# Turning the hidden activations of an expert layer on VectorE and through memory instead of on TensorE

## Chip, cores and metric

One NeuronCore of a Trainium2 chip runs the whole program. The metric is the time of one execution on the device, in microseconds (us).

## What is computed

Three layers in a row, all in float32, for 2 x 768 tokens of width 512. A retention layer (attention with decay) of 8 heads and a convolution layer come first; the change does not touch them. The third layer is a mixture of experts:

```
for each token s of batch b:
    e = argmax(x @ w_gate)  or the expert of the token before (local gate)
    p = softmax(x @ w_gate)
    h = max(x @ w1[e], 0)          # w1: 512 x 1024, 8 experts
    out = p[e] * (h @ w2[e])       # w2: 1024 x 512
```

## The kernel before

The tokens are sorted by expert on the chip and cut into blocks of 128 rows; each block belongs to one expert, and a table `tab` holds the first and last block of each. With these inputs 17 blocks run, numbered 0 to 16.

A product in this kernel is made from high and low parts: an operand is cast to a shorter float (ScalarE, the high part), the remainder is a subtraction (VectorE or GpSimd, the low part), and `three()` issues three TensorE matmuls, at L961 (high by low), L962 (low by high) and L963 (high by high). `wx` holds high and low parts of w1 and w2 for two experts (slots 0 and 1), `raw_w1` and `raw_w2` what SP's queue has loaded of them (L353, 1 MB a DMA, two for each of w1 and w2).

For a block g the steps are:
- `gather(g)` on GpSimd fetches its 128 rows of x; `turn_x` (L1214) turns them on TensorE in four 128x128 pieces; ScalarE's `x_hi` (L625) and VectorE's `x_lo` (L891) make the parts of `xT`.
- `through_w1` makes 24 matmuls into two PSUM banks (`psP1`), and adds 1 to `p1_done` after each bank. ScalarE's `relu` (L620) writes them to `hs`, tokens on the partitions.
- `turn_h` turns `hs` on TensorE in eight 128x128 pieces (L1262) into `psHT`; ScalarE's `h_hi` (L632) and VectorE's `h_lo` (L899) make the two parts of `hT`, in two halves each.
- `through_w2` makes 24 matmuls into `psO`; VectorE's `evac_out` (L905) scales them into `os`, and GpSimd's `scatter` (L449) writes the rows out.

TensorE's `step` interleaves two blocks, in this order:

```
through_w1(g + 1, slot_next)
turn_x(g + 2)
through_w2(g, e, slot)
turn_h(g + 1, True)
```

Each engine works through its own queue in order. Between the blocks of one expert it runs `plain(e)`, a loop over the blocks but the last. At the last block of an expert the other engines also prepare weights: ScalarE casts four pieces of w1 of expert e + 2 (`weights_hi(0, ...)`, L570), then `relu`, `x_hi`, then four pieces of w2 of expert e + 1, then `h_hi`. VectorE takes three low parts of w1 and the first two of w2 (L882), GpSimd the last of w1 and the last two of w2 (L426). `through_w2` waits for all four low parts of its w2 (`w2_lo`). SP loads w1 of expert e + 1 once the low parts of w1 before are done, and w2 of expert e once those of w2 before are done. The step from the last block of expert 6 to expert 7 and the blocks of expert 7 are written out separately.

Of the kernel before, what the change touches and what calls it, by code (L numbers as in the profile page):

```python
# [68 lines left out]
GF = P // WG  # L69
CV = 6  # L70


# [39 lines left out]
def build(nc, qkv, w_in, conv_w, w_out, w_out_t, w_gl, w_exp, decay_c, const_c, first_c, out):  # L112
    x2_rows = nc.dram_tensor("x2_rows", (T, DM), F32, kind="Internal").ap()
    x2_early = nc.dram_tensor("x2_early", (T - 2 * P, DM), F32, kind="Internal").ap()
    KB = 1024
    BASE = 16512
# [31 lines left out]
    xT = at("xT", [P, 2, KD, P], F32R, 128)  # L148
    hT = at("hT", [P, 2, KF, P], F32R, 132)
    hs = at("hs", [P, FF], F32, 140)  # L150
    os_ = at("os", [P, DM], F32, 194)

# [51 lines left out]
    with ctx:  # L204
# [79 lines left out]
        h_done = sem("h_done")  # L284
        ht_tr = sem("ht_tr")
        hT_hi, hT_done = sem("hT_hi"), sem("hT_done")
        p2_done = sem("p2_done")
# [16 lines left out]

        block = ctx.enter_context(nc.Block())

        def is_last(e):
# [211 lines left out]
        def _(act):  # L519
# [34 lines left out]
            act.wait_ge(small_in, 32)  # L554
            def weights_hi(w, e, slot):

                for n in range(4):
# [12 lines left out]
                    nc.scalar.copy(wx[:, slot, 0, c], raw).then_inc(wx_hi[w], 1)  # L570
# [56 lines left out]
            def h_hi(g, later):  # L627
                if later:
                    act.wait_ge(p2_done, g)
                for a in range(2):  # L630
                    act.wait_ge(ht_tr, 2 * g + a + 1)
                    nc.scalar.copy(hT[:, 0, 4 * a:4 * a + 4, :].rearrange("p k t -> p (k t)"),  # L632
                                   psHT[:, 512 * a:512 * a + 512]).then_inc(hT_hi, 1)

            def plain(e):

                first, last = block_range(act, e)
                with act.If(first < last):
                    with act.Fori(first, last) as g:
                        relu(g + 1, True)  # L640
                        x_hi(g + 2)
                        h_hi(g + 1, True)
                return last
# [10 lines left out]
            x_hi(1)  # L654
            h_hi(0, False)
            with act.Fori(0, E - 2, 2) as ee:
                for s in range(2):
# [4 lines left out]
                    weights_hi(0, e + 2, s)  # L662
                    relu(last + 1, True)
                    x_hi(last + 2)
                    weights_hi(1, e + 1, 1 - s)
                    h_hi(last + 1, True)
            last = plain(E - 2)
# [8 lines left out]
        def _(dve):  # L676
# [218 lines left out]
            def h_lo(g):  # L895
                for a in range(2):
                    hi, lo = (hT[:, w, 4 * a:4 * a + 4, :].rearrange("p k t -> p (k t)") for w in range(2))
                    dve.wait_ge(hT_hi, 2 * g + a + 1)
                    nc.vector.tensor_tensor(lo, psHT[:, 512 * a:512 * a + 512], hi.bitcast(F32),  # L899
                                            ALU.subtract).then_inc(hT_done, 1)  # L900

            def evac_out(g):
                dve.wait_ge(p2_done, g + 1)
                dve.wait_ge(scattered, 16 * g + 16)
                nc.vector.tensor_scalar(os_[:], psO, pslot[:, bass.ds(g, 1)], None, ALU.mult).then_inc(o_done, 1)  # L905

            def plain(e):

                first, last = block_range(dve, e)
                with dve.If(first < last):  # L910
                    with dve.Fori(first, last) as g:
                        x_lo(g + 2)
                        evac_out(g)
                        h_lo(g + 1)
                return last
# [13 lines left out]
            with dve.Fori(0, E - 2, 2) as ee:  # L929
                for s in range(2):  # L930
                    e = ee + s
                    last = plain(e)
                    weights_lo(0, e + 2, s, range(3))
                    x_lo(last + 2)
                    weights_lo(1, e + 1, 1 - s, range(2))
                    evac_out(last)
                    h_lo(last + 1)
            last = plain(E - 2)
# [9 lines left out]
        def _(pe):  # L948
# [293 lines left out]
            def through_w2(g, e, slot):  # L1242
# [21 lines left out]

            def step(g, e, slot, slot_next):

                through_w1(g + 1, slot_next)
                turn_x(g + 2)
                through_w2(g, e, slot)
                turn_h(g + 1, True)  # L1270

            def plain(e, slot):

                first, last = block_range(pe, e)
                with pe.If(first < last):
                    with pe.Fori(first, last) as g:
                        step(g, e, slot, slot)
                return last
# [26 lines left out]
            pe.wait_ge(w1_lo_dve, E)  # L1305
            step(last_block, E - 2, 0, 1)
            last_block = plain(E - 1, 1)
# [42 lines left out]
```

## Time and profile before

| | |
|---|---|
| median of 3 runs | 433.14 us (432.61 to 433.22) |
| profiled execution | 432.46 us, of which the span from first to last instruction is 430.7 us |
| TensorE (PE) busy | 413.1 us, 96% of the span |
| VectorE (DVE), ScalarE (ACT), GpSimd (POOL) busy | 223.1, 196.0 and 149.6 us |
| mean granted clock of TensorE | 0.991 of full speed |
| moved by DMA | 67.77 MB |

The expert layer with its products in blocks fills the span from about 209 us on. PE's busy time counts overlapping matmul records, so it says that the engine hardly waits and not that it is at its peak.

### The profile page before, as it was taken

The numbers are of one execution on the slowest core, as the hardware profiler recorded it, in microseconds if no ns is written. First come the engines' busy times: TensorE is split into PE (matmuls) and PEld (weight loads), VectorE is DVE, ScalarE is ACT, GpSimd is POOL, SyncE is SP. The second block draws the span as 40 slices with busy tenths as digits, with TensorE's granted clock in tenths as the row PEclk, the third lists the DMA queues.
The fourth block names the chain that finished last, engine by engine and source line by source line (L and its number), as shares of the span: only waits on it lengthen the run. The fifth ranks groups of instructions, "written<-read, shape, count | busy, mean of one in ns | idle before, by whom it ended". The sixth has DMA issues, their size and how long they took to land.

```text
span 430.7 us, 7239 instructions
## 1 busy us (share of the span) xinstructions
PE 413.1 (96%) x2641; PEld 349.0 (81%) x2642; DVE 223.1 (52%) x290; ACT 196.0 (46%) x276; POOL 149.6 (35%) x125
## 2 busy tenths in 40 slices
PE   7699999999999999999889999999999999999992
PEld 4588889987889987779778888888888888888862
DVE  4478837875002879389785422117642461726340
ACT  2244566862114666280435522128751472827440
POOL 3440884000000000015562821124882282653661
PEclk9999999999999999999999999999999999999997
DMA  8989900000321006742149391110479108366110
GB/s 299 414 336 372 420 22 2 0 2 0 148 97 49 2 0 258 328 148 97 50 157 419 132 410 52 49 50 24 173 278 414 67 25 330 128 229 235 36 33 9
DMA packets 15578, 67.77 MB, mean 157 GB/s; under 512 B 2559, under 2 KB 3583, under 8 KB 11200
## 3 DMA queue, kind: packets, MB, share of 16 engines
q1 hardware_dynamic: 12352, 58.88, 34.8%
q0 software_dynamic: 2912, 8.13, 5.8%
q8 instruction: 17, 0.28, 0.3%
q10 hardware_dynamic: 288, 0.41, 0.3%
q14 instruction: 9, 0.07, 0.1%
HBM read 58.49 MB, written 10.22 MB: 160 GB/s over the span
## 4 chain that ended last, share of the span: by engine, by line
PE 84%; DMA 5%; DVE 4%; ACT 2%; POOL 2%; SPq 1%; issue 1%; POOLq 0%; DVEq 0%
PE ps L961 24%; PE ps L963 23%; PE ps L962 23%; DMA kv<-qkv 5%; DVE wx L882 3%; PE ps L1262 3%; PE ps L1214 2%; PE ps L1012 1%; PE ps L1062 1%; PE ps L1009 1%; PE ps L991 1%; ACT wx L570 1%; POOL wx L426 1%; PE ps L975 1%; PE ps L1071 1%
## 5 line engine op out<-in xcount | busy, mean ns | idle before, releaser
L426 POOL TENSOR_TENSOR wx<-raw_w,wx 128x1024 fp32r<-128x1024 f32 x21 | 53.5, 2563 | 14.7 <-ACT wx L570 14.6
L961 PE MATMUL ps<-wx,xT 128*128 128x512 f32 x136 | 54.7, 402 | 2.4 <-DVE xT L891 1.5
L570 ACT CAST wx<-raw_w 128x1024 fp32r<-128x1024 f32 x56 | 54.8, 1057 | 1.9 <-issue 1.3
L961 PE MATMUL ps<-wx,hT 128*128 128x512 f32 x136 | 54.6, 401 | 0.7 <-POOL wx L426 0.7
L963 PE MATMUL ps<-wx,hT 128*128 128x512 f32 x136 | 53.1, 391 | 0.0
L963 PE MATMUL ps<-wx,xT 128*128 128x512 f32 x136 | 53.1, 391 | 0.0
L962 PE MATMUL ps<-wx,xT 128*128 128x512 f32 x136 | 53.0, 389 | 0.0
L962 PE MATMUL ps<-wx,hT 128*128 128x512 f32 x136 | 52.9, 389 | 0.0
L882 DVE TENSOR_TENSOR wx<-raw_w,wx 128x1024 fp32r<-128x1024 f32 x35 | 48.0, 1419 | 4.8 <-ACT wx L570 4.0
L632 ACT CAST hT<-ps 128x512 fp32r<-128x512 f32 x34 | 18.3, 590 | 57.1 <-PE ps L1262 57.1
L470 POOL TENSOR_TENSOR bk<-ge 128x240 f32<-128x240 f32 x1 | 0.6, 587 | 123.0 <-DVE ge L843 123.0
L961 PE MATMUL ps<-x,win 128*128 128x384 f32 x128 | 43.2, 337 | 0.0
L963 PE MATMUL ps<-x,win 128*128 128x384 f32 x128 | 42.8, 334 | 0.0
L962 PE MATMUL ps<-x,win 128*128 128x384 f32 x128 | 42.8, 334 | 0.0
L905 DVE TENSOR_SCALAR os<-ps,pslot 128x512 f32<-128x512 f32 x17 | 12.8, 751 | 57.1 <-PE ps L963 52.1
L620 ACT ACTIVATE hs<-ps 128x512 f32<-128x512 f32 x34 | 20.1, 597 | 46.1 <-PE ps L963 46.1
L961 PE MATMUL ps<-wout,hg 128*128 128x512 f32 (+1 forms) x104 | 40.1, 386 | 0.0
L891 DVE TENSOR_TENSOR xT<-ps,xT 128x512 fp32r<-128x512 f32 x17 | 11.7, 691 | 54.1 <-ACT xT L625 54.1
L962 PE MATMUL ps<-wout,hg 128*128 128x512 f32 (+1 forms) x104 | 38.9, 374 | 0.0
L963 PE MATMUL ps<-wout,hg 128*128 128x512 f32 (+1 forms) x104 | 38.9, 374 | 0.0
L750 DVE SCALAR_TENSOR_TENSOR cv<-hpad,cvw,cv 128x768 f32<-128x768 f32 x16 | 16.9, 1058 | 40.7 <-ACT cv L586 40.5
L449 POOL DMA_INDIRECT out<-os,snow x17 | 18.2, 1069 | 44.5 <-DVE os L905 32.9
(162 smaller groups left out, 813.3 us busy)
## 6 DMA issues: line engine op xcount, KB each, us to landing
raw_w<-w_exp SPq DMA_DIRECT2D x28, 1024.0 KB, 8.7
qk<-qkv SPq DMA_DIRECT2D x7, 768.0 KB, 7.4
kv<-qkv SPq DMA_DIRECT2D x6, 768.0 KB, 9.7
raw_first<-w_exp SPq DMA_DIRECT2D x4, 1024.0 KB, 8.1
x_rows<-x2n SPq DMA_DIRECT2D x12, 256.0 KB, 2.4
x_early<-x2n SPq DMA_DIRECT2D x10, 256.0 KB, 2.1
win_raw<-w_in SPq DMA_DIRECT2D x4, 512.0 KB, 8.9
woutT<-w_out_t SPq DMA_DIRECT2D x1, 2048.0 KB, 12.7
```

The costliest lines, as they stand in the source:

```text
L426: ins = nc.gpsimd.tensor_tensor(wx[:, slot, 1, c], raw, wx[:, slot, 0, c].bitcast(F32), ALU.subtract)
L449: nc.gpsimd.indirect_dma_start(out_rows, bass.IndirectOffsetOnAxis(snow[:, 0:1], 0), os_[:], None, bounds_check=T - 1, oob_is_err=False).t ...
L570: nc.scalar.copy(wx[:, slot, 0, c], raw).then_inc(wx_hi[w], 1)
L620: nc.scalar.activation(hs[:, 512 * a:512 * a + 512], psP1[:, 512 * a:512 * a + 512], ACT.Relu).then_inc(h_done, 1)
L632: nc.scalar.copy(hT[:, 0, 4 * a:4 * a + 4, :].rearrange("p k t -> p (k t)"), psHT[:, 512 * a:512 * a + 512]).then_inc(hT_hi, 1)
L750: nc.vector.scalar_tensor_tensor(c[:], hp[:, 0:S], cvw[:, f, 0:1], c[:], ALU.mult, ALU.add).then_inc(tap0, 1)
L882: ins = nc.vector.tensor_tensor(wx[:, slot, 1, c], raw, wx[:, slot, 0, c].bitcast(F32), ALU.subtract)
L905: nc.vector.tensor_scalar(os_[:], psO, pslot[:, bass.ds(g, 1)], None, ALU.mult).then_inc(o_done, 1)
L961: mm(o, lh, rl, start=first, stop=False)
L962: mm(o, ll, rh, start=False, stop=False)
L963: return mm(o, lh, rh, start=False, stop=last)
L1262: last = nc.tensor.transpose(psHT[:, P * k:P * k + P], hs[:, P * k:P * k + P], ident)
```

## The change

For the blocks of experts 0 to 6, other than block 0 and the first block of expert 7, `turn_h` on TensorE goes. In its place:
- VectorE's `turn_h` reads the two banks of `psP1` and writes `hs`, with each 32x32 square transposed (two instructions a block). It takes the place of ScalarE's `relu`, and stands in VectorE's queue ahead of `x_lo`.
- ScalarE's `turn_out` issues one DMA of `hs` (512 KB) to a buffer `h_rows` in memory; `turn_in` waits for it and issues four DMAs, each to 32 partitions of a new tile `hq`, in pieces of 1 KB. Together these put the features on the partitions.
- ScalarE's `hq_hi` makes the high part from `hq` with a ReLU, VectorE's `hq_lo` the low part with a maximum and a subtraction in one instruction.
- `hT` is laid out with the eight feature tiles innermost, so TensorE reads the 128 tokens of a tile at a step of 32 bytes. This holds for all blocks.
- At a change of expert ScalarE's w2 pieces are split: pieces 0 and 1 ahead of `turn_in`, 2 and 3 behind it.

```diff
-    hT = at("hT", [P, 2, KF, P], F32R, 132)
+    hT = at("hT", [P, 2, P, KF], F32R, 132)
     hs = at("hs", [P, FF], F32, 140)
-    os_ = at("os", [P, DM], F32, 194)
+    os_ = at("os", [P, DM], F32, 192)
+    hq = at("hq", [P, P, KF], F32, 194)
...
+        def half_h(w, a):
+            return hT[:, w, :, 4 * a:4 * a + 4]
+
+        def half_ps(a):
+            return psHT[:, 512 * a:512 * a + 512].rearrange("p (k t) -> p t k", t=P)
...
+            def turn_out(g):
+                act.wait_ge(h_done, 2 * g + 2)
+                act.dma_start(h_rows, hs[:]).then_inc(h_out, 16)
+
+            def turn_in(g):
+                act.wait_ge(h_out, 16 * g)
+                act.wait_ge(hT_done, 2 * g)
+                for c in range(P // TR):
+                    act.dma_start(hq[TR * c:TR * c + TR].rearrange("i (q j) k -> i q (j k)", j=TR),
+                                  h_rows[:, KF * TR * c:KF * TR * c + KF * TR].rearrange("(q i) n -> i q n", q=P // TR)
+                                  ).then_inc(h_in, 16)
+
+            def hq_hi(g):
+                act.wait_ge(h_in, 16 * (P // TR) * g)
+                act.sem_inc(ht_tr, 2)
+                act.wait_ge(p2_done, g)
+                for a in range(2):
+                    nc.scalar.activation(half_h(0, a), hq[:, :, 4 * a:4 * a + 4], ACT.Relu).then_inc(hT_hi, 1)
...
-                        relu(g + 1, True)
-                        x_hi(g + 2)
-                        h_hi(g + 1, True)
+                        if is_last(e):
+                            relu(g + 1, True)
+                            x_hi(g + 2)
+                            h_hi(g + 1, True)
+                        else:
+                            turn_out(g + 1)
+                            x_hi(g + 2)
+                            turn_in(g + 1)
+                            hq_hi(g + 1)
...
+            act.wait_ge(x2_stored[(TT - 1) % 3], 32 * (TT // 3) - 16)
...
                     weights_hi(0, e + 2, s)
-                    relu(last + 1, True)
+                    turn_out(last + 1)
                     x_hi(last + 2)
-                    weights_hi(1, e + 1, 1 - s)
-                    h_hi(last + 1, True)
+                    weights_hi(1, e + 1, 1 - s, (0, 1))
+                    turn_in(last + 1)
+                    weights_hi(1, e + 1, 1 - s, (2, 3))
+                    hq_hi(last + 1)
...
+            def turn_h(g):
+                dve.wait_ge(ht_tr, 2 * g)
+                for a in range(2):
+                    dve.wait_ge(p1_done, 2 * g + a + 1)
+                    nc.vector.transpose(
+                        hs[:].rearrange("t (c j k) -> t k c j", c=P // TR, k=KF)[:, 4 * a:4 * a + 4],
+                        psP1[:, 512 * a:512 * a + 512].rearrange("t (k c i) -> t k c i", c=P // TR, i=TR)
+                    ).then_inc(h_done, 1)
+
+            def hq_lo(g):
+                for a in range(2):
+                    hi, lo = half_h(0, a), half_h(1, a)
+                    dve.wait_ge(hT_hi, 2 * g + a + 1)
+                    nc.vector.scalar_tensor_tensor(lo, hq[:, :, 4 * a:4 * a + 4], 0.0, hi.bitcast(F32),
+                                                   ALU.max, ALU.subtract).then_inc(hT_done, 1)
...
                     weights_lo(0, e + 2, s, range(3))
+                    turn_h(last + 1)
                     x_lo(last + 2)
                     weights_lo(1, e + 1, 1 - s, range(2))
                     evac_out(last)
-                    h_lo(last + 1)
+                    hq_lo(last + 1)
...
-                    last = three(psO, hT[:, 0, k, :], hT[:, 1, k, :], wx[:, slot, 0, c], wx[:, slot, 1, c],
+                    last = three(psO, hT[:, 0, :, k], hT[:, 1, :, k], wx[:, slot, 0, c], wx[:, slot, 1, c],
...
-            def step(g, e, slot, slot_next):
+            def step(g, e, slot, slot_next, on_pe=False):
 
                 through_w1(g + 1, slot_next)
                 turn_x(g + 2)
                 through_w2(g, e, slot)
-                turn_h(g + 1, True)
+                if on_pe:
+                    turn_h(g + 1, True)
```

## Rows read from the trace of the kernel before

**Rows 1.** The page's first part: busy time and share of each engine.

```profile
PE 413.1 (96%) x2641; PEld 349.0 (81%) x2642; DVE 223.1 (52%) x290; ACT 196.0 (46%) x276; POOL 149.6 (35%) x125
```

**Rows 2.** Waits, 225 to 430 us: who waited for whom, us in total, times, longest.

```profile
ACT hT L632 <- PE ps L1262: 57.1, 15, 5.4
...
PE ps L961 <- POOL wx L426: 0.7, 1, 0.7
```

**Rows 3.** Chain of work in order of time: start, us, what.

```profile
291.30 0.88 PE ps L1262 x8
297.65 0.44 PE ps L1214 x4
303.56 0.88 PE ps L1262 x8
```

**Rows 4.** Costliest groups: L632 of the page, the others from 225 us on.

```profile
L632 ACT CAST hT<-ps 128x512 fp32r<-128x512 f32 x34 | 18.3, 590 | 57.1 <-PE ps L1262 57.1
...
L899 DVE TENSOR_TENSOR hT<-ps,hT 128x512 fp32r<-128x512 f32 x32 | 20.6, 685 | 2.4 <-ACT hT L632 1.8
L905 DVE TENSOR_SCALAR os<-ps,pslot 128x512 f32<-128x512 f32 x17 | 12.8, 751 | 57.1 <-PE ps L963 52.1 <-DMA out<-os,snow 5.0
```

**Rows 5.** Issues on ScalarE's queue (timeline, start, us); SP's 256 KB stores (L368).

```profile
0.80 0.45 ACTq L520 DMA_DIRECT2D con<-first_c  x1
...
L368 SPq DMA_DIRECT2D x_rows<-x2n x12: 320/433/657, 112.6 to 208.3; - x12
...
DMA to landing us min/median/max: 2.0/2.4/4.7
```

**Rows 6.** Timeline at changes of expert; the last row is of the chain.

```profile
231.47 3.90 ACT L570 CAST wx<-raw_w 128x1024 fp32r<-128x1024 f32 x4
...
292.78 3.90 ACT L570 CAST wx<-raw_w 128x1024 fp32r<-128x1024 f32 x4
...
390.86 3.91 ACT L570 CAST wx<-raw_w 128x1024 fp32r<-128x1024 f32 x4
...
293.88 3.50 DVE L882 TENSOR_TENSOR wx<-raw_w,wx 128x1024 fp32r<-128x1024 f32 x3
...
301.85 4.85 POOL L426 TENSOR_TENSOR wx<-raw_w,wx 128x1024 fp32r<-128x1024 f32 x2
...
310.35 0.23 PE ps L961
```

**Rows 7.** Issue to landing: weights 380 to 383 us, scatters at 281.0 and 381.3.

```profile
L353 SPq DMA_DIRECT2D raw_w<-w_exp x4: 333/338/532, 380.4 to 381.9; - x4
DMA to landing us min/median/max: 4.7/8.9/12.5
...
L449 POOL DMA_INDIRECT out<-os,snow x1: 1010/1010/1010, 281.0 to 281.0; - x1
DMA to landing us min/median/max: 2.8/2.8/2.8
...
L449 POOL DMA_INDIRECT out<-os,snow x1: 1014/1014/1014, 381.3 to 381.3; - x1
DMA to landing us min/median/max: 7.1/7.1/7.1
```

**Rows 8.** Weight loads: state (20-byte step), kv (packed), hT before; ns min/median/max or mean.

```profile
L1009 PEld LDWEIGHTS ps<-qs,state x160: 186/191/230, 10.6 to 54.1; 128*64 128x64 f32 x160
...
29.02 0.31 PEld L1009 LDWEIGHTS ps<-qs,state 128*64 128x64 f32 x4
...
L1012 PEld LDWEIGHTS ps<-probs,kv x192: 132/138/230, 10.2 to 54.4; 128*64 128x64 f32 x192
...
L963 PEld LDWEIGHTS ps<-wx,hT 128*128 128x128 f32 x135 | 25.3, 188 | 5.5
```

**Rows 9.** Stretches at the end: length, busy PE to POOL, granted clock, DMA share, GB/s.

```profile
425.00:427.00 2.00, 0.00 (x0) 0.00 (x0) 0.00 (x0) 0.00 (x0) 0.95 (x1) 0.76 0.05 13
427.00:430.70 3.70, 0.00 (x0) 0.00 (x0) 0.00 (x0) 0.00 (x0) 0.00 (x0) 0.50 0.00 0
```

More of the change, by code:

```diff
@@ L70 @@
 CV = 6
+TR = 32
 def constants():
@@ L114, in build @@
     x2_early = nc.dram_tensor("x2_early", (T - 2 * P, DM), F32, kind="Internal").ap()
+    h_rows = nc.dram_tensor("h_rows", (P, FF), F32, kind="Internal").ap()
     KB = 1024
@@ L285, in build @@
         ht_tr = sem("ht_tr")
+        h_out, h_in = sem("h_out"), sem("h_in")
         hT_hi, hT_done = sem("hT_hi"), sem("hT_done")
@@ L554, in _, with weights_hi @@
             act.wait_ge(small_in, 32)
-            def weights_hi(w, e, slot):
-                for n in range(4):
+            def weights_hi(w, e, slot, pieces=range(4)):
+                for n in pieces:
                     c = slice(4096 * w + 1024 * n, 4096 * w + 1024 * n + 1024)
@@ L631, in h_hi @@
                     act.wait_ge(ht_tr, 2 * g + a + 1)
-                    nc.scalar.copy(hT[:, 0, 4 * a:4 * a + 4, :].rearrange("p k t -> p (k t)"),
-                                   psHT[:, 512 * a:512 * a + 512]).then_inc(hT_hi, 1)
+                    nc.scalar.copy(half_h(0, a), half_ps(a)).then_inc(hT_hi, 1)
+            def turn_out(g):
[14 more added lines that the diff above has]
+                    nc.scalar.activation(half_h(0, a), hq[:, :, 4 * a:4 * a + 4], ACT.Relu).then_inc(hT_hi, 1)
             def plain(e):
@@ L896, in h_lo @@
                 for a in range(2):
-                    hi, lo = (hT[:, w, 4 * a:4 * a + 4, :].rearrange("p k t -> p (k t)") for w in range(2))
+                    hi, lo = half_h(0, a), half_h(1, a)
                     dve.wait_ge(hT_hi, 2 * g + a + 1)
-                    nc.vector.tensor_tensor(lo, psHT[:, 512 * a:512 * a + 512], hi.bitcast(F32),
+                    nc.vector.tensor_tensor(lo, half_ps(a), hi.bitcast(F32),
                                             ALU.subtract).then_inc(hT_done, 1)
@@ L905, in evac_out @@
                 nc.vector.tensor_scalar(os_[:], psO, pslot[:, bass.ds(g, 1)], None, ALU.mult).then_inc(o_done, 1)
+            def turn_h(g):
[8 more added lines that the diff above has]
+                for a in range(2):
+                    hi, lo = half_h(0, a), half_h(1, a)
+                    dve.wait_ge(hT_hi, 2 * g + a + 1)
+                    nc.vector.scalar_tensor_tensor(lo, hq[:, :, 4 * a:4 * a + 4], 0.0, hi.bitcast(F32),
+                                                   ALU.max, ALU.subtract).then_inc(hT_done, 1)
             def plain(e):
@@ L911, in plain @@
                     with dve.Fori(first, last) as g:
+                        if not is_last(e):
+                            turn_h(g + 1)
                         x_lo(g + 2)
                         evac_out(g)
-                        h_lo(g + 1)
+                        if is_last(e):
+                            h_lo(g + 1)
+                        else:
+                            hq_lo(g + 1)
                 return last
@@ L1276, in plain @@
                     with pe.Fori(first, last) as g:
-                        step(g, e, slot, slot)
+                        step(g, e, slot, slot, is_last(e))
                 return last
@@ L1305, in _ @@
             pe.wait_ge(w1_lo_dve, E)
-            step(last_block, E - 2, 0, 1)
+            step(last_block, E - 2, 0, 1, True)
             last_block = plain(E - 1, 1)
```

## The prediction

> **What bounds the kernel now.** I read the busy shares first. TensorE (PE) is busy for 96% of the span, the others for half of it or less [rows 1]; the reader is to see that only PE's work and PE's waits cost time. The waits of the expert stage, from 225 us on, confirm it. The long ones are of engines that wait for PE. The one wait that PE itself has there is 0.7 us, for GpSimd's low parts of the last w2 [rows 2]. The chain of work in order of time then gives the rhythm: from one group of eight turns of the hidden block (L1262) to the next, 291.30 to 303.56, is 12.26 us, and the eight turns hold 0.88 us of it on the chain [rows 3]. A gain has to come out of that 0.88 us; a loss comes from whatever makes PE wait.
>
> Seventeen blocks run: 34 casts by L632, two a block [rows 4]. Where ScalarE begins to cast w1 marks a change of expert: six times, first at 231.47 and last at 390.86 us [rows 6], with five, one, three, two and two periods between them. So experts 0 to 6 own blocks 0-1, 2-6, 7, 8-10, 11-12, 13-14 and 15, and expert 7 block 16. The changed code turns block 0 and block 16 on PE still, so 15 turns go.
>
> **Removed.** 15 turns by 0.88 us: 13.2 us at most. ScalarE's two ReLUs of a block go as well; they lie in its idle time, since it is busy for 46% of the span, and bring nothing.
>
> **Added, in a plain quiet block.** I count from 0, the end of the block's w1 product. PE then turns x (0.44), runs w2 of the block before (5.5), w1 of the next block (5.5) and turns x again, and wants this block's hT at 0.44 + 5.48 + 5.47 + 0.44 = 11.8 us; the new period is 12.26 - 0.88 = 11.38 us. What hT needs now:
> - VectorE's transposes of 512 columns out of PSUM. No row shows one. The nearest, of other VectorE work on 512 PSUM columns, take 685 to 751 ns [rows 4]; I take 0.75, with 0.5 and 1.4 (twice the rate and half of it) as bounds. The second ends at 0.8.
> - The trip out, 512 KB. Issue on ScalarE's queue holds it for 0.45 us and more, on SP's for 0.32 and more [rows 5]. 256 KB stores land 2.0 to 2.4 us after issue [rows 5], and a further 256 KB at the 0.3 MB a us of a weight burst (4.2 MB in 14 us, [rows 7]) adds 0.9: I take 2.9. Landed at 3.7.
> - The trip back in four DMAs, 0.45 us of the queue each: the last is issued at 5.05 and lands about 2.2 later, at 7.3. Pieces of 1 KB occur in no load here; 1.8 to 4 us is the bound.
> - ScalarE's high part (0.59) and VectorE's low part (0.69): first half at 8.6, second at 9.3.
>
> That is 3.2 us before PE wants it, so a quiet plain block keeps its 0.88 us. The margin is the point. The loop through VectorE's queue (transpose, out, in, low part, next transpose) has no slack beyond it. The new wait for x2's stores lies long behind those stores and costs nothing; SP's and GpSimd's queues get nothing new.
>
> **Added, at a change of expert.** ScalarE must also cast eight pieces of weights, 3.9 us for four, and GpSimd needs 4.85 us for the last two low parts of w2 [rows 6]. Today those end at 306.70 and PE wants them at 310.35: 3.6 us to spare. Now four things go in ahead of them. Zero is the end of w1 for the old expert's last block. Its hT is cast by 8.4 and not earlier, since the trip is slower than PE's turn. Then w1's four casts run 8.4 to 12.3 and VectorE's three low parts to 13.0; behind them in VectorE's queue stand the transposes, to 14.5 (PE wants the PSUM banks at 17.3, so no stall there). The trip out lands at 17.4; ScalarE casts x and w2's first two pieces until 17.6, issues four DMAs until 19.4, and only then casts pieces 2 and 3, until 21.4. GpSimd starts at 20.4 and ends at 25.3. PE wants w2 at 11.38 + 11.82 = 23.2: a stall of 2.1 us where none was. Six changes: 12.6 us. With issues at 0.1 us and trips at the low bound it is nothing; with transposes of 1.4 us and trips of 4 us it is 5 us each.
>
> **Added, in the weight bursts.** GpSimd's last low part releases SP, which issues 4 MB at once; those land over 13 to 14 us (380.4 to 381.9 + 12.5) [rows 7]. The next block's trip starts at just that time, 25.0 against 25.3. The same scatter of 256 KB lands after 2.8 us in a quiet stretch and after 7.1 in a burst [rows 7]. I charge 4.3 us to each of the two trips: hT is ready 8.6 us later, against 3.2 us of margin and the 0.7 that the stall before gave: 4.7 us of stall. Bounds: 0, if the queues share by bytes (0.52 MB at that 0.3 MB a us, 1.7 us a trip, 3.4 in all against 3.9); about 8, if each of the 512 pieces waits behind a weight packet, since then the trip ends with the burst. Six blocks lie in bursts (1, 3, 8, 9, 12, 14): 28 us, 0 to 48.
>
> The Trainium skill's page "DMA: Bandwidth & Descriptors", section "Queues, rings and completion order", says that a DMA engine goes round the queues packet by packet. By that, pieces of 1 KB beside weight rows of 8 KB get a ninth of the engine and the return trip lasts as long as the burst, so the six stalls would be 8 us each, 48 and not 28. The slower scatter agrees in sign; no row has 1 KB pieces in a burst.
>
> **Knock-on.** Three changes of expert (last blocks 7, 12, 14) come right behind such a stall. There PE and the casts start from the same late hT: ScalarE's head start of 3.4 us (8.4 against 11.8) is gone, and the stall grows by about 3 us. Three times: 9 us.
>
> **Sum.** -13.2 + 12.6 + 28 + 9 = +36.4 us. The profiled execution took 432.46 us (span 430.7 and 1.8 around it), the median of the runs is 0.7 above it: 433.1 + 36.4 is 469.5, say 470.
>
> **Rivals.**
> - *The weights of w2 load slower.* hT is now read by PE at a step of 32 bytes. Loads of 64 columns at a step of 20 bytes take 191 ns, packed ones 138, and w2's loads of 128 columns 188 under a matmul pitch of 227 [rows 8]. Scaled, 188 + 2 x 53 = 294 ns: if the record's length is what counts, each of 24 matmuls in 17 blocks grows by 67 ns, 27 us, of which about half hides in the stalls: 480 to 495. Against it: there four such loads lie in 0.31 us [rows 8], so they follow each other faster than their records are long. The Trainium skill's page "Advanced Engine Details and Errata", section "SBUF Cachelines", says that reads pay when each falls in another 16-byte line; a step of 32 bytes does, and the trace's 191 against 138 agrees. Chance 0.13.
> - *The bursts cost nothing, the changes of expert do.* Byte-wise sharing adds the 3.4 us worked out above to a chain with 3.9 of margin. Then -13.2 + 12.6 gives about 433, to 445 with stalls of 4 us. Chance 0.14, of which 0.03 is no change.
> - *Faster.* If the trips are quick (issue 0.1, 2.2 out, 2.0 in), w2's last low part is ready at 22.5, before the 23.2, and the bursts fit in the margin: 13.2 us are kept, or 420 to 432. It decides at trips and issues some 2.1 us shorter than mine, in all the changes at once. The 0.45 us on ScalarE's own queue and the 7.1 us scatter speak against it. Chance 0.10.
> - *PE's clock falls too.* PE does nothing after its last matmul at 423, and the granted clock reads 0.76 from 425 to 427 and 0.50 (1.2 GHz) after that [rows 9]. A stall of 6 to 8 us could do the same, and matmuls after it would take twice the 0.23 us for some us: up to 2 us a stall, 12 in all. It is the top of the range, not a case of its own.
>
> **How the numbers follow.** The forecast (stalls at changes of expert and in bursts) has 0.63: from 445 (low ends of the burst charge) to 500 (48 + 12.6 + 9 + 12 - 13.2 = 68). The strided loads have 0.13, cheap bursts 0.14, faster 0.10. A range of 438 to 503 leaves out the faster case, the lower third of the cheap bursts and 0.05 above. What a measurement can tell from no change is 0.2%, 0.9 us: faster 0.10, same 0.03, slower 0.87.
>
> **What the profile would show.** Right: PE waits by name for the low parts of hT and of wx, busy share of PE down to about 88%; L1262 with 16 records; quiet plain blocks at 11.4 us and blocks in bursts at 15 to 20; landing of the return trip near 2.2 us when quiet and 6 or more in bursts. Wrong: w2's pitch above 0.227 us (the first rival); an issue on ScalarE's queue near 0.1 us or landings that do not grow in bursts (the second and third); transposes far from 0.75 us.

## The result and the profile after

The changed kernel takes 507.72 us (median of 4 runs, 507.3 to 508.29), the kernel before 432.88 in the same session: a ratio of 1.174, with a 95% interval of 1.171 to 1.177. That is 74.8 us more, where 37 were forecast; it lies 4.7 us above the top of the range.

Busy shares (the page's first part), then the chain that ended last, by engine and by line:

```profile
PE 431.2 (85%) x2520; PEld 370.8 (73%) x2522; DVE 267.2 (53%) x320; ACT 181.7 (36%) x246; POOL 150.8 (30%) x125
...
PE 41%; DMA 26%; DVE 12%; ACT 6%; issue 6%; ACTq 4%; DVEq 2%; SPq 1%; POOL 1%; POOLq 0%
DMA h_rows<-hs 12%; PE ps L1023 12%; PE ps L1024 11%; PE ps L1025 11%; DMA hq<-h_rows 10%; DVE wx L922 5%; DVE hs L951 5%; DMA kv<-qkv 4%; ACT wx L580 4%; ACTq L654 3%; ACT hT L664 2%; DVE hT L960 2%; PE ps L1074 1%; PE ps L1124 1%; PE ps L1071 1%
```

PE fell from 96% [rows 1] to 85%, and 22% of the span is now chain inside the two trips through memory. (In this kernel `three()` is at L1023 to L1025, the ReLU of `hq` at L664, the low part at L960, the transposes at L951, the store of h at L647, its loads at L654, SP's weight loads at L363.)

Waits from 225 to 505 us: who for whom, us in total, times, longest.

```profile
ACT hT L664 <- DMA hq<-h_rows: 106.5, 15, 17.5
PE ps L1023 <- DVE hT L960: 48.4, 10, 9.5
PE ps L1023 <- POOL wx L436: 4.9, 1, 4.9
PE ps L1023 <- DVE xT L931: 3.1, 2, 2.5
```

ScalarE waited for PE for 57.1 us [rows 2]; now it waits for memory, and PE waits ten times for hT. GpSimd's low parts of w2, which the prediction made the late ones at a change of expert, are named once here (in the run without bursts below, four times).

Groups from 225 us on, shapes apart (x, busy us, mean ns, idle time before and for whom):

```profile
L951 DVE STREAM_TRANSPOSE hs<-ps 128x512 f32<-128x512 f32 x30 | 32.2, 1143 | 1.6 <-PE ps L1025 1.6
L960 DVE SCALAR_TENSOR_TENSOR hT<-hq,hT 128x512 fp32r<-128x512 f32 x30 | 31.4, 1087 | 79.4 <-ACT hT L664 79.4
L664 ACT ACTIVATE hT<-hq 128x512 fp32r<-128x512 f32 x30 | 17.3, 623 | 106.5 <-DMA hq<-h_rows 106.5
L1025 PEld LDWEIGHTS ps<-wx,hT 128*128 128x128 f32 x136 | 45.0, 331 | 2.9
```

The transposes take 1.14 us and not 0.75; the loads of hT take 331 ns where they took 188 [rows 8]; the low part averages 1.09 us though a quiet one (block 5) takes 0.69.

The same two trips, in a quiet block (5) and in one that meets a weight burst (9); ScalarE's timeline (start, us, engine, line, idle time before):

```profile
299.75 0.35 ACTq L647 DMA_DIRECT2D h_rows<-hs  x1
302.43 1.90 ACTq L654 DMA_DIRECT2D hq<-h_rows  x4
307.10 1.17 ACT L664 ACTIVATE hT<-hq 128x512 fp32r<-128x512 f32 x2 [6.30 <-DMA hq<-h_rows]
...
362.85 0.35 ACTq L647 DMA_DIRECT2D h_rows<-hs  x1
372.86 2.35 ACTq L654 DMA_DIRECT2D hq<-h_rows  x4
378.33 1.15 ACT L664 ACTIVATE hT<-hq 128x512 fp32r<-128x512 f32 x2 [14.43 <-DMA hq<-h_rows]
```

The loads are issued as soon as the store has landed: 2.68 us after its issue in the quiet block, 10.0 us in the other. The chain of work says the same of block 9, in order of time, from its transposes to those of block 10:

```profile
360.77 2.06 DVE hs L951 x2
...
362.85 9.98 DMA h_rows<-hs
...
374.68 3.54 DMA hq<-h_rows
...
378.33 0.64 ACT hT L664
...
378.99 0.57 DVE hT L960
...
380.20 1.12 DVE hs L951
```

This loop (transposes, store, loads, high part, low part, next transposes) takes 19.4 us with no wait for PE in it: it sets the pace here. In quiet blocks PE sets it, but the loop is close behind. Ahead of block 5's second transpose VectorE waited 1.16 us for PE, and ahead of block 6's 0.39:

```profile
298.58 1.14 DVE L951 STREAM_TRANSPOSE hs<-ps 128x512 f32<-128x512 f32 x1 [1.16 <-PE ps L1025]
```

SP's burst was issued at 360.5 to 362.5, and its last megabyte landed 12.6 us later:

```profile
L363 SPq DMA_DIRECT2D raw_w<-w_exp x4: 327/332/333, 360.5 to 362.5; - x4
...
DMA to landing us min/median/max: 4.7/7.8/12.6
```

So this store, issued last, ended some 2 us before the burst did. Block 1's ended 8 us before it: its burst is of 6 MB (issued at 221.7 to 225.5, last landing at 244.2). The stores of blocks 1, 3, 8, 9, 12 and 14 took 9.5, 9.3, 6.4, 10.0, 9.9 and 9.8 us; the other nine 2.65 to 2.68. A quiet block's period, from store to store (299.75 to 311.71), is 11.96 us, against 12.26 before [rows 3]; from the start of one w2 to that of the next, quiet blocks take 11.88 to 11.93.

### The profile page after: what moved, and what is told of

It reads as the page before. It is cut to its first block, busy times and chain, and to the rows that moved or that the text cites. A ratio compares the mean times of both kernels' runs of the same rounds, so it can differ in the third digit from the quotient of the medians.

```text
span 505.5 us, 7058 instructions
## 1 busy us (share of the span) xinstructions
PE 431.2 (85%) x2520; PEld 370.8 (73%) x2522; DVE 267.2 (53%) x320; ACT 181.7 (36%) x246; POOL 150.8 (30%) x125
## 4 chain that ended last, share of the span: by engine, by line
PE 41%; DMA 26%; DVE 12%; ACT 6%; issue 6%; ACTq 4%; DVEq 2%; SPq 1%; POOL 1%; POOLq 0%
DMA h_rows<-hs 12%; PE ps L1023 12%; PE ps L1024 11%; PE ps L1025 11%; DMA hq<-h_rows 10%; DVE wx L922 5%; DVE hs L951 5%; DMA kv<-qkv 4%; ACT wx L580 4%; ACTq L654 3%; ACT hT L664 2%; DVE hT L960 2%; PE ps L1074 1%; PE ps L1124 1%; PE ps L1071 1%
## 5 line engine op out<-in xcount | busy, mean ns | idle before, releaser
L1023 PE MATMUL ps<-wx,hT 128*128 128x512 f32 x136 | 66.4, 488 | 53.4 <-DVE hT L960 48.4
L1023 PEld LDWEIGHTS ps<-wx,hT 128*128 128x128 f32 x136 | 44.7, 329 | 59.2 <-DVE hT L960 50.7
L436 POOL TENSOR_TENSOR wx<-raw_w,wx 128x1024 fp32r<-128x1024 f32 x21 | 52.4, 2509 | 73.8 <-ACT wx L580 73.7
L960 DVE SCALAR_TENSOR_TENSOR hT<-hq,hT 128x512 fp32r<-128x512 f32 x30 | 31.4, 1087 | 79.4 <-ACT hT L664 79.4
L1024 PE MATMUL ps<-wx,hT 128*128 128x512 f32 x136 | 62.1, 457 | 0.0
L1025 PE MATMUL ps<-wx,hT 128*128 128x512 f32 x136 | 61.6, 453 | 0.0
L1023 PE MATMUL ps<-wx,xT 128*128 128x512 f32 x136 | 54.2, 399 | 5.6 <-DVE xT L931 4.8
L664 ACT ACTIVATE hT<-hq 128x512 fp32r<-128x512 f32 x30 | 17.3, 623 | 106.5 <-DMA hq<-h_rows 106.5
L1025 PE MATMUL ps<-wx,xT 128*128 128x512 f32 x136 | 53.7, 395 | 0.0
L922 DVE TENSOR_TENSOR wx<-raw_w,wx 128x1024 fp32r<-128x1024 f32 x35 | 49.6, 1465 | 2.9 <-ACT wx L580 2.9
L1025 PEld LDWEIGHTS ps<-wx,hT 128*128 128x128 f32 x136 | 45.0, 331 | 2.9
L1024 PEld LDWEIGHTS ps<-wx,hT 128*128 128x128 f32 x136 | 45.1, 332 | 2.5
L1023 PE MATMUL ps<-x,win 128*128 128x384 f32 x128 | 43.2, 337 | 0.0
L1025 PE MATMUL ps<-x,win 128*128 128x384 f32 x128 | 42.8, 334 | 0.0
L1023 PE MATMUL ps<-wout,hg 128*128 128x512 f32 (+1 forms) x104 | 40.1, 386 | 0.0
L1025 PE MATMUL ps<-wout,hg 128*128 128x512 f32 (+1 forms) x104 | 38.9, 374 | 0.0
L945 DVE TENSOR_SCALAR os<-ps,pslot 128x512 f32<-128x512 f32 x17 | 12.7, 748 | 47.5 <-PE ps L1025 30.4
```

Of the source, the lines that this page charges most:

```text
L436: ins = nc.gpsimd.tensor_tensor(wx[:, slot, 1, c], raw, wx[:, slot, 0, c].bitcast(F32), ALU.subtract)
L664: nc.scalar.activation(half_h(0, a), hq[:, :, 4 * a:4 * a + 4], ACT.Relu).then_inc(hT_hi, 1)
L922: ins = nc.vector.tensor_tensor(wx[:, slot, 1, c], raw, wx[:, slot, 0, c].bitcast(F32), ALU.subtract)
L960: nc.vector.scalar_tensor_tensor(lo, hq[:, :, 4 * a:4 * a + 4], 0.0, hi.bitcast(F32), ALU.max, ALU.subtract).then_inc(hT_done, 1)
L1023: mm(o, lh, rl, start=first, stop=False)
L1024: mm(o, ll, rh, start=False, stop=False)
```

## The experiments

All ratios are against the kernel before, run on the same chip. "A trip" is the store of h with its four loads.

**The stride by itself.** The kernel before, with only the layout of hT changed:

```diff
-    hT = at("hT", [P, 2, KF, P], F32R, 132)
+    hT = at("hT", [P, 2, P, KF], F32R, 132)
...
-                    last = three(psO, hT[:, 0, k, :], hT[:, 1, k, :], ...
+                    last = three(psO, hT[:, 0, :, k], hT[:, 1, :, k], ...
```

> The kernel before (TensorE still turns every block) with one thing of the change: hT laid out so that TensorE reads it at a step of 32 bytes, and the two halves written there from PSUM. Theory 'loads': the changed kernel's trace has w2's matmuls 0.245 us apart at full clock where they were 0.227, so 24 x 17 x 0.018 = 7.3 us slower, about 440 us; weight loads of 330 ns against 188. Theory 'trip' (the way through memory is all that costs): within 1 us of 433. The page's rule on cache lines only says slower.

440.65 us, ratio 1.019 (1.013 to 1.026): 7.9 us more than the kernel before beside it (432.75). Weight loads of hT, and w2's matmuls in the timeline:

```profile
L968 PEld LDWEIGHTS ps<-wx,hT 128*128 128x128 f32 x136 | 45.0, 331 | 0.0
...
301.45 0.41 PE L967 MATMUL ps<-wx,hT 128*128 128x512 f32 x1
301.70 0.41 PE L968 MATMUL ps<-wx,hT 128*128 128x512 f32 x1
```

A load's record grew by 143 ns, the distance between matmuls only from 0.227 to 0.245 us: 0.018 x 24 x 17 is 7.3 us. Loads overlap, so the length of the record is not their price. From w2 to w2 each block takes 12.77 us here, 12.26 before.

**The stride undone.** The changed kernel with hT packed; the two casts read `hq` at the step instead:

```diff
-    hT = at("hT", [P, 2, P, KF], F32R, 132)
+    hT = at("hT", [P, 2, KF, P], F32R, 132)
...
-   nc.scalar.activation(half_h(0, a), hq[:, :, 4 * a:4 * a + 4], ACT.Relu)
+   nc.scalar.activation(half_h(0, a), hq[:, :, 4 * a:4 * a + 4].rearrange("p t k -> p k t"), ACT.Relu)
```

> The changed kernel with hT packed again (tokens innermost); ScalarE and VectorE read hq at a step of 32 bytes and write hT packed. Theory 'loads' adds its share everywhere: 500 us or a little less, w2 at 0.227 us a matmul. Theory 'trip': TensorE waits for the trip anyway, so only blocks in quiet stretches and the end gain, 2 to 4 us: 504 to 506. If the casts with a step cost more than packed ones, the rival is 508 or more.

515.95 us, ratio 1.191 (1.187 to 1.196), slower still. The same groups as above:

```profile
L960 DVE SCALAR_TENSOR_TENSOR hT<-hq,hT 128x512 fp32r<-128x512 f32 x30 | 41.6, 1421 | 87.5 <-ACT hT L664 87.5
L664 ACT ACTIVATE hT<-hq 128x512 fp32r<-128x512 f32 x30 | 32.6, 1135 | 101.8 <-DMA hq<-h_rows 101.8
```

A ScalarE read at a step of 32 bytes costs 1135 ns instead of 623, and these casts are on the path. Even quiet blocks lose then: their stores come 12.7 and 13.2 us apart. Of the two places tried for the stride, TensorE is the cheaper.

**No bursts.** SP's loads behind the first four (4 of the first burst's 6 MB) bring only 64 of each 2048 columns. So most weights stay those of earlier experts, while every instruction is as it was. It was done to the changed kernel and to the one before:

```diff
-                    sp.dma_start(area[:, 2048 * a:2048 * a + 2048],
+                    sp.dma_start(area[:, 2048 * a:2048 * a + n],
...
+            both(1, 0, 2048)
+            both(2, 1, 64)
+            with sp.Fori(3, E - 2, 2) as ee:
```

> The changed kernel without the weight bursts: from the third load on, SP moves 64 columns of each 2048 (the numbers of the later experts are wrong, the instructions the same). Left in: the first load of 6 MB. Theory 'trip in bursts': five stores of h land after 2.7 us and not 9.7, 35 us, the loads back give 1 to 2 us each, and the clock no longer falls: 455 to 465 us. Theory 'order at a change of expert' (casts of w2 behind the trip) or 'VectorE's own added work': the time stays above 490.

> The kernel before with the same small weight loads, as the measure for the run above. All theories: TensorE sets the pace with or without the bursts, so 431 to 433.5 us.

Changed: 465.56 us, ratio 1.075 (1.069 to 1.081). Before: 432.42, ratio 0.998 (0.994 to 1.002). Without the later bursts the changed kernel gains 42 us and the one before nothing. Block 9's trip in this run:

```profile
343.12 0.35 ACTq L651 DMA_DIRECT2D h_rows<-hs  x1
...
346.02 1.81 ACTq L658 DMA_DIRECT2D hq<-h_rows  x4
```

2.9 us out, where it was 10.0. Only block 1, whose burst was left in but for its last third, still has a store of 9.5 us, and the next block's store follows 21.8 us later. 33 us of the loss remain. PE's waits from 225 us on:

```profile
PE ps L1027 <- POOL wx L440: 11.6, 4, 3.0
...
PE ps L1027 <- DVE hT L964: 10.9, 3, 5.1
```

One of these is block 1's (5.14 us). The other six are those of the six changes of expert, 2.80 to 2.98 us each and 17.3 in all, four of them for GpSimd's low part of w2.

**Is it the trip's own size?** The store cut to 64 of 1024 columns (256-byte rows), each load to 32 rows of 256 bytes. The low part and w2's product then work on partly empty data.

```diff
-                act.dma_start(h_rows, hs[:]).then_inc(h_out, 16)
+                act.dma_start(h_rows[:, 0:64], hs[:, 0:64]).then_inc(h_out, 16)
```

> The changed kernel with the trip cut to 64 columns of h: the store is still 128 rows, of 256 bytes and not 4 KB; the four loads back are 32 rows each of 256 bytes (what comes back is mostly zeros from a clearing of hq that costs VectorE about 1 us at the start; the product is not the reference's). It asks how the queues share an engine in a weight burst. If by packets, the store has as many packets as before (8 an engine) and still lands after 8 to 10 us, the time stays at 490 or more. If by bytes, the store lands after 2 to 3 us in bursts as well, and the time is that without bursts, 455 to 468 us.

478.83 us, ratio 1.105 (1.094 to 1.116). A quiet block (6) and one in a burst (9):

```profile
301.06 0.36 ACTq L647 DMA_DIRECT2D h_rows<-hs  x1
302.55 1.82 ACTq L654 DMA_DIRECT2D hq<-h_rows  x4
...
347.41 0.35 ACTq L647 DMA_DIRECT2D h_rows<-hs  x1
355.31 2.03 ACTq L654 DMA_DIRECT2D hq<-h_rows  x4
```

A sixteenth of the bytes takes 1.5 us when quiet and still 7.9 in the burst (7.1 to 8.9 over six blocks). So the store does not wait for its own bytes at a shared rate. The time lies between the two expectations (490 or more, 455 to 468); the loads back got quicker, 3.9 us in block 9 from first issue to cast, against 5.5 in the changed kernel.

**Is it the size of the weights' pieces?** The same weights laid out in memory so that SP's loads consist of 1 KB pieces instead of 8 KB rows:

```diff
-                    sp.dma_start(area[:, 2048 * a:2048 * a + 2048],
+                    sp.dma_start(area[:, 2048 * a:2048 * a + 2048].rearrange("p (c n) -> p c n", n=256),
```

> The changed kernel with the expert weights laid out in memory so that each weight load moves pieces of 1 KB and not rows of 8 KB; same bytes. Sharing by packets: a packet of the trip then waits behind 1 KB and not 8 KB, the store lands after 3 to 5 us in a burst, and 25 to 35 us come back if the loads themselves don't slow: 475 to 485. Sharing by bytes, or a fixed delay per packet beside a busy queue: stores stay near 9.7 us and the time at 505 or above, for smaller pieces can only slow the weights.

513.77 us, ratio 1.185 (1.176 to 1.194). Block 9:

```profile
362.14 0.35 ACTq L647 DMA_DIRECT2D h_rows<-hs  x1
370.21 1.76 ACTq L654 DMA_DIRECT2D hq<-h_rows  x4
379.51 1.15 ACT L664 ACTIVATE hT<-hq 128x512 fp32r<-128x512 f32 x2 [16.33 <-DMA hq<-h_rows]
```

With weights in pieces of 1 KB the store still takes 8.1 us, 7.8 to 8.5 in five of the bursts. What it gained the loads back lost: from their first issue to the cast they take 9.3 us in block 9, 5.5 in the changed kernel. The Trainium skill's page "DMA: Bandwidth & Descriptors", section "Queues, rings and completion order", has an engine go round the queues packet by packet. The section counts 9 to 17 descriptors in a typical packet. With a row as one descriptor, an estimate from this figure is that a whole 1 MB load in 8 KB rows (eight rows for each of 16 engines) can be one turn, and that the store, eight rows an engine too, waits for one such turn: some 3.3 us at 0.3 MB a us. The store was 7.4 us late, and changing the piece eightfold changed its 10 us by less than 2. So these runs do not follow a fair round between the two queues; what they follow instead stays open.

**Is it what is already queued?** SP waits for each megabyte before it issues the next:

```diff
+                    if landed is not None:
+                        sp.wait_ge(done[a], landed)
```

> The changed kernel with SP waiting for each 1 MB of weights to land before it issues the next, so that never more than 1 MB (8 rows an engine) stands ahead. If the trip waits behind what was issued before it (first come, first served), the store in a burst lands after at most 5 us and the time falls to 475 to 490. If the queues take turns, the store is as slow as before (8 to 10 us), bursts get longer, and the time is 505 to 520.

497.59 us, ratio 1.148 (1.131 to 1.165). Block 14, 3.9 us (block 9 took 6.0):

```profile
441.94 0.35 ACTq L649 DMA_DIRECT2D h_rows<-hs  x1
445.81 2.34 ACTq L656 DMA_DIRECT2D hq<-h_rows  x4
```

With one megabyte outstanding at a time a store in a stream of weights takes 3.6 to 6.0 us in six blocks and 6.6 to 7.8 in three (1, 2 and 4). So most stores are quicker when less is queued ahead. It is not a plain line in order of issue: block 1's store took 9.5 us with 6 MB issued ahead of it in the changed kernel, and 9.5 with 4 MB in the run without later bursts. The stream now lasts longer and catches nine stores instead of six, so only some 10 us are won.

**The bursts held back** until the endangered block has its loads (for block 8 only its store) behind it:

```diff
+HELD = {2: 3, 3: 8, 4: 9, 5: 12, 6: 14}
...
+                    if e == 3:
+                        sp.wait_ge(h_out, 16 * HELD[e])
+                    elif e > 1:
+                        sp.wait_ge(h_in, 16 * (P // TR) * HELD[e])
```

> The changed kernel with SP holding each weight burst back until the block that it fell on has its loads back (for the single-block expert 2: until its store has landed). Theory 'a burst of 13 us hits a trip wherever it stands, since a trip fills two thirds of every block': the same delay moves to the next block, and weights come late at experts of two blocks; 500 to 520 us. Rival 'only the unlucky place costs': 470 to 480.

501.27 us, ratio 1.160 (1.153 to 1.167): 6.5 us won. Block 3's store is quick now (3.0 us), and block 4's meets the burst (9.6 us, from 278.27 to 287.87). A trip starts every 12 us, and a burst lasts 13 to 16 here from its first issue to its last landing, so a burst can't be put between two trips. Held, it also made w1's casts wait 8.1 us for their data.

**Clock.** 20 spare matmuls in the step at each change of expert, ahead of the w2 in it, which is that of the old expert's last block (1, 6, 7, 10, 12 and 14):

```diff
+                warm_up(fill, bank(7))
```

> The changed kernel with 20 idle matmuls (512 columns, bf16, into an unused bank, 4.3 us) ahead of w2 in each step at a change of expert, to keep the clock up where TensorE waits for hT. Theory 'clock' (a good part of the loss is matmuls at half the clock after a stall): w2 behind these stalls back from 0.427 to 0.245 us a matmul, and 8 to 15 us come back. Theory 'trip sets the pace': those matmuls lie beside the next trip, so less than 3 us come back or a few are lost.

508.38 us, ratio 1.173 (1.163 to 1.183); the mean granted clock rose from 0.932 to 0.950 and the time stayed. This does not show that the fallen clock costs nothing, for the spare work costs time as well. In block 6 PE had waited for nothing; now it spends

```profile
320.90 4.26 PE L1016 MATMUL ps<-warm 128*128 128x512 bf16 x19
```

ahead of w2, and the block takes 16.1 us and not 11.9; block 10 takes 17.9 and not 14.3. And the w2 of the first block of a new expert, which stands behind the stall of the change, has no spare work ahead of it: block 13's takes 7.3 us in this run.

What the clock costs can be read from stretches of w2's 24 matmuls in the changed kernel: block 7 behind a stall of 2.8 us, block 3 behind one of 8.5, and quiet block 5 (length, busy PE to POOL, granted clock, DMA share, GB/s):

```profile
337.67:344.92 7.25, 7.25 (x24) 6.57 (x24) 7.25 (x6) 2.53 (x3) 5.45 (x4) 0.76 0.92 359
284.67:292.65 7.98, 7.98 (x23) 6.90 (x24) 3.21 (x4) 0.59 (x1) 0.00 (x0) 0.67 0.34 117
310.67:316.48 5.81, 5.81 (x26) 5.81 (x25) 1.70 (x2) 0.59 (x1) 1.37 (x3) 1.00 0.49 161
```

In block 3 the first twelve matmuls stand 0.427 us apart and the rest 0.245, so 2.2 us are lost, as the prediction had it. Behind the stalls of the changes of expert it happens too, though not each time: blocks 2 and 13 waited 2.7 and 2.6 us and have a w2 of 5.85. In the run without bursts all six have a w2 of 7.3 us or more. Where the block behind it did not wait, the loss is paid in full: blocks 3 and 9 of that run take 13.4 us from w2 to w2 (259.56 to 272.92 and 340.65 to 354.02) where quiet ones take 11.9.

**The changes of expert taken out.** There PE turns again; the trip is left to the nine blocks inside `plain`:

```diff
-                    turn_out(last + 1)
+                    relu(last + 1, True)
...
-                    turn_in(last + 1)
-                    weights_hi(1, e + 1, 1 - s, (2, 3))
-                    hq_hi(last + 1)
+                    h_hi(last + 1, True)
```

> The changed kernel with TensorE's turn kept at changes of expert; the trip is left in the nine blocks 1, 3 to 6, 9, 10, 12 and 14. Five of these lie in weight bursts. Theory 'bursts 40, changes of expert 25': 433 + 7.7 (step of 32 bytes) + 40 - 9 x 0.88 = 473 us, 468 to 480. If the changes of expert cost little by themselves, the time stays near 500.

> Turns on TensorE at the changes of expert, the trip through memory only inside the blocks of one expert (nine blocks), and from the third weight load on SP loads only 64 of each 2048 columns (most weights stay those of the experts before; the instructions are the same). If what is left without the bursts (465.6 us) is the price of the trip at the changes of expert, this is 433 - 9 x 0.9 + 7.7 for the reads at a step of 32 bytes + about 10 for the first weight burst, which is left in = 443 us. If it is instead a price of every block with a trip, 9 of 15 trips keep 60% of the 33 us: 453 us.

484.94 us, ratio 1.121 (1.115 to 1.126). The second is the same with the small weight loads: 443.81 us, ratio 1.026 (1.021 to 1.032). The table shows how the two edits stand to each other:

| | bursts | without the later bursts | difference |
|---|---|---|---|
| 15 trips | 507.7 | 465.6 | 42.1 |
| 9 trips, none at a change of expert | 484.9 | 443.8 | 41.1 |
| difference | 22.8 | 21.8 | |

They add up without overlap: the later bursts cost 41 to 42 us in both, and the six trips at changes of expert cost 22 us more than six turns on PE. Some 4.3 us of the 42 lie in block 1, whose burst the small loads cut from 6 MB to 4 (21.63 us from w2 to w2 against 17.31). Of the five later bursts the kernel with nine trips has only four on a trip (3, 9, 12 and 14; block 8 turns on PE), so a burst on a trip costs it 9 us each. In the last run PE waits like this:

```profile
PE ps L1026 <- DVE hT L964: 5.6, 1, 5.6
...
PE ps L1026 <- POOL wx L440: 2.5, 4, 0.9
```

**What is late at a change of expert.** Block 7 meets no burst. After, in the changed kernel (timeline, VectorE, GpSimd and PE, with their idle time before):

```profile
324.50 2.25 DVE L951 STREAM_TRANSPOSE hs<-ps 128x512 f32<-128x512 f32 x2
326.78 0.35 ACTq L647 DMA_DIRECT2D h_rows<-hs  x1
...
329.43 1.76 ACTq L654 DMA_DIRECT2D hq<-h_rows  x4
...
332.36 4.70 POOL L436 TENSOR_TENSOR wx<-raw_w,wx 128x1024 fp32r<-128x1024 f32 x2 [3.58 <-ACT wx L580]
...
334.92 3.29 DVE L960 SCALAR_TENSOR_TENSOR hT<-hq,hT 128x512 fp32r<-128x512 f32 x2 [3.09 <-ACT hT L664]
...
337.67 0.82 PE L1023 MATMUL ps<-wx,hT 128*128 128x512 f32 x1 [2.79 <-DVE hT L960]
```

The order is as predicted: GpSimd's low parts of w2, cast behind the trip, end at 337.06, and `through_w2` waits for them. The profile names VectorE's low part, which ends last: two take 3.29 us beside GpSimd's subtraction, 1.29 when GpSimd is idle. The low part of before, with one input in PSUM, took 685 ns throughout [rows 4]. The Trainium skill's page "SBUF — State Buffer", section "SBUF: two separate sides", says that a VectorE operation with two inputs in SBUF and a GpSimd operation that reads SBUF exclude each other, whoever starts first. The change moved exactly this operand from PSUM to SBUF, and the trace agrees: GpSimd works from 332.36 to 337.06, VectorE's first low part is issued at 334.92, and PE, which needs only this first one, starts at 337.67, 0.6 us after GpSimd's end. Where PE waited for GpSimd itself, in the run without bursts, it started 0.13 us after that end (block 7: 323.50, then 323.63). By these rows, as an estimate, VectorE's share of this stall of 2.79 us is about 0.5; the rest is GpSimd's lateness, as the prediction had it.

Two edits try these two arrivals. Shorter pieces for GpSimd, so that VectorE gets in between:

```diff
+                    for i in range(0, 1024, 256):
+                        d = slice(4096 * w + 1024 * n + i, 4096 * w + 1024 * n + i + 256)
+                        ins = nc.gpsimd.tensor_tensor(wx[:, slot, 1, d], raw[:, i:i + 256], ...
```

> The changed kernel with each of GpSimd's low parts of 1024 columns cut in four of 256. Theory 'VectorE's op with both inputs in SBUF waits until GpSimd's running instruction ends': its first low part of hT at a change of expert falls from 1.6-2.6 us to under 1.4, and 1 to 2 us come back at six changes, 496 to 502 us. Rival 'they share a path at a fixed rate': the low part stays as slow and the time at 506 to 509.

516.77 us, ratio 1.197 (1.190 to 1.203), slower. Two groups:

```profile
L438 POOL TENSOR_TENSOR wx<-raw_w,wx 128x256 fp32r<-128x256 f32 x83 | 66.6, 835 | 68.3 <-ACT wx L582 67.8 <-issue 0.5
L1025 PE MATMUL ps<-wx,hT 128*128 128x512 f32 x128 | 64.4, 503 | 59.8 <-DVE hT L962 32.1 <-POOL wx L438 27.7
```

VectorE's low part fell from 1087 to 827 ns, but four short pieces take GpSimd 3.34 us where one long took 2.51, and PE now waits 27.7 us for GpSimd instead of 4.9. The wait changed hands, which fits two arrivals within 0.6 us of each other.

All four casts of w2 ahead of the loads, so that GpSimd is through earlier:

```diff
-                    weights_hi(1, e + 1, 1 - s, (0, 1))
+                    weights_hi(1, e + 1, 1 - s)
                     turn_in(last + 1)
-                    weights_hi(1, e + 1, 1 - s, (2, 3))
```

> The changed kernel with ScalarE casting all four pieces of w2 ahead of the four loads back at a change of expert. The prediction's step said that GpSimd's last low part of w2 comes too late because its casts stand behind the trip; if so this gives about 2 us at each of six changes, 496 us. The traces say that TensorE waited for VectorE's low part of hT there, which ran 1.6 us and more instead of 0.65 while GpSimd was at work (theory 'shared path'). By that, the loads come back 2 us later but the low part then runs at its full speed: the gains cancel, 505 to 510 us.

> All four w2 pieces cast ahead of the loads back, with the same small weight loads (most weights stay those of the experts before). If the order was worth 12.5 us because GpSimd's low parts then no longer run beside VectorE's hq_lo and are ready earlier, the gain is there without bursts too: 465.6 - 9 to 12 = 454 to 457 us. If the gain came from which block a burst met (the store of block 9 took 3.0 us there, not 10.0), nothing is left of it without bursts: 464 to 467 us.

495.18 us, ratio 1.145 (1.138 to 1.152): 12.5 us better than the change as it was. With small weight loads 460.26, ratio 1.063 (1.058 to 1.069), 5.3 better than the same without this edit. So less than half of the gain is the order by itself, 0.9 us a change of expert, between the two expectations (454 to 457, 464 to 467); the rest came with the bursts. Block 9's store left at 362.10, when the burst had nearly gone (last landing 363.8), and its loads were issued at 365.07, 3.0 us later. But block 8 then met the burst harder and PE waited 10.3 us for it: from w2 to w2, blocks 8, 9 and 10 together take 51.8 us in place of 56.3. How the other 3 us or so arise was not followed up.

In the run with small loads PE waits for hT 1.5 us in blocks 2, 7 and 11 and not at all in 8, 13 and 15, but for `xT` at the changes (9.7 us in six waits): the transposes, 2.3 us, stand ahead of `x_lo` in VectorE's queue. So most of what the order gave at one wait was lost at another.

## Why the prediction was wrong

The direction and the two places, changes of expert and bursts, were right. No rival came true as a whole. The sizes were wrong, and nearly all in one direction:

| step | forecast | measured | from |
|---|---|---|---|
| 15 turns removed | -13.2 | -13.2 | 0.88 a block; quiet blocks: 12.77 (e1) less 11.9 |
| reads at a step of 32 bytes | 0 | +7.9 | e1, stride alone |
| six changes of expert | +12.6 | +27 | 21.8 of the table and 6 x 0.88 |
| what is left with nine trips and without the later bursts | } | +11 | 443.8 - 432.7 + 7.9 (nine turns) - 7.9 |
| bursts taken out in e3 | } +37 | +42 | e3 |
| sum | +36.4 | +74.8 | |

The measured column closes by construction, since its fourth line is a remainder. By the trace 7.6 of its 11 us lie in blocks 1 and 2, behind the first burst.

- **Trips in the bursts** (28 and 9 of knock-on forecast, 53 measured). The charge, "4.3 us to each of the two trips", had the halves wrong and the sum nearly right. It took the delay from one scatter issued early in its burst. The store of h goes out behind the last megabyte: 6.7 to 7.4 us late in five of six bursts. The loads are 0 to 4.7 late, depending on what is left. Together that is 8.0 to 8.4 us in blocks 9, 12 and 14, 9.6 and 11.5 in 3 and 1, and 3.7 in 8, against 8.6. That this fits is in part luck. The step that failed is what was taken off it, "3.2 us of margin and the 0.7". The margin was counted to the time at which PE wants hT, but the loop through VectorE's queue closes earlier. By the prediction's own times the low part ends at 9.3, two transposes behind it at 10.8, and they are due at 12.2: 1.4 us and not 3.2. Measured were 1.16 and 0.39 us. So block 9 took 7.4 us more than a quiet one (19.3 against 11.9), and blocks 1, 3, 12 and 14 took 9.7, 8.9, 7.2 and 7.5 more, where 4.7 were forecast. Behind them, in blocks 4 and 10, came another 2.1 and 2.3 us of slow matmuls.
- **The fair round** over packets, weighed beside it, gave 8 us a block, which is about what was measured, but not by its mechanism: the loads were to suffer and mostly the store did, and the delay hardly depended on the size of either side's pieces.
- **Knock-on** (9 us in the 37). The last blocks in bursts are 1, 12 and 14, not 7, 12 and 14; the count stays three. Behind them, blocks 2, 13 and 15 take 17.2 to 17.5 us, where block 7, behind no burst, takes 15.1: 2 us each and not 3.
- **Changes of expert** (12.6 forecast, 27 measured). The mechanism held: w2's last low parts come late, and without bursts four of six waits of PE name them. The size of the stall did not, 2.8 to 3.0 us against 2.1. VectorE's low part, held by GpSimd, is about 0.5 of it where it ends last; the transposes took 1.14 us against 0.75, within the bounds given. The larger error is a term left out: behind such a stall w2 runs at a fallen clock, 7.3 us against 5.84. As an estimate from these rows, 6 x (2.9 + 1.5) is 26 of the 27 us, if each slow w2 is paid in full; blocks 3 and 9 show that for two of them.
- **Clock.** Its size behind a long stall was right (2.2 us against "up to 2"). But the prediction kept it for stalls of 6 to 8 us and for the top of the range, and put nothing into the sum. It came behind stalls of 3 us too. No run tests the clock alone.
- **Strided loads**, a rival at 27 us and nothing in the sum. Both were wrong: it is 7.9. The evidence was in [rows 8]: the overlap of loads spoke for a small price, and the sum should have held it.
- **Quiet blocks** were forecast at 11.4 us and take 11.9 from w2 to w2. The difference is the stride: 12.77 against 12.26 in the run that has it alone. The full 0.88 us of the turn was kept.
- The range put the highest sum at 500. It took the top of every term but gave the strided loads nothing; with the 7.9 it would have reached 508.

No version beats the kernel before. In a quiet block the change gains 0.88 us and its stride takes 0.5 back. Only blocks 5 and 6 ran like that; 4 and 10 still had slow matmuls of the block before, and every other block with a trip had a burst or a change of expert.

## What to carry to other kernels

A trip through memory of half a megabyte costs 2.7 us out and 4.5 back, from the first of the four issues to the cast, only when the queues are empty; price it by a transfer that was issued behind everything else of a burst, not by the first similar row. Count the slack around every loop that the new steps close, not only to the engine that wants the result: here it was 3.2 us by one count and about 1 by the other. Price what a stall costs after it has ended, too: w2 took 7.3 us in place of 5.84 behind stalls of 3 us. When an operand moves from PSUM to SBUF, look for what else reads SBUF at that moment: two low parts took 3.29 us beside GpSimd and 1.29 without. And where work leaves the busiest engine for a chain of five dependent steps with about 1 us of slack a block, the loss at every place where the slack is already spent (six bursts, six changes of expert) outweighs 0.88 us in each block.

## What was unexpected of the hardware

- A store of 32 KB beside 4 MB of queued loads on another queue took 7.1 to 8.9 us, against 1.5 alone; 512 KB took 9.3 to 10.0 mostly, against 2.65. Size hardly matters. With one megabyte of weights outstanding at a time it was 3.6 to 7.8.
- A weight load at a step of 32 bytes takes 331 ns against 188, yet spaces the matmuls by 18 ns more only.
- A ScalarE read at the same step takes 1135 ns for 512 elements in place of 623.
- A transpose in 32x32 squares of 512 float32 columns out of PSUM takes 1.14 us on VectorE, against 0.69 to 0.75 for its other work on as many.
